# Attention before two gated layers: the last tile's causal mask added to the sums by GpSimd, and a mean's halves in two banks

### What is the reference?

```python
# q, k, v: (4, 8, 576, 64); f: (4, 8, 576)
scores = matmul(q, k.transpose(0, 1, 3, 2)) / sqrt(64)
cum = cumsum(log(clip(f, 1e-4, 1.0)), axis=-1)
decay = cum[:, :, :, None] - cum[:, :, None, :]
scores = where(causal, -1e9, scores + decay)      # causal: keys behind the query
attn = exp(scores - max(scores)); attn = attn / (sum(attn) + 1e-9)
x = matmul(attn, v)                               # then (2304, 512)
xn = x / sqrt(mean(x * x, axis=-1) + 1e-6) * rms_g
h = (silu(xn @ w_gate) * (xn @ w_val)) @ w_out    # d_ff 1536
g = silu(h @ w_in)                                # second layer, d_ff 2048
return g @ w_out2
```

### What was edited?

From pair 1 on, the last tile's mask is no product any more. GpSimd waits for the pair's `cum_t` and adds `mask_tail` to its last 64 columns, behind the four selects on `cum_b`; VectorE's `shift` of that tile waits for this addition instead of for the transfer. The two halves of the early mean go to bank 5 and bank 4, are multiplied one behind the other before the last tile's scores, and are taken by VectorE and ScalarE, one half each; the counts of the semaphores follow.

```diff
-        first_mean_view = banks[:, 5, QB:QB + TT // 2]
+        def first_mean_view(half):
+            return banks[:, 5 - half, QB:QB + TT // 2]
...
                                             compare_op=ALU.is_ge, fill=MASK, base=0, pattern=[[0, 2], [-1, P]],
                                             channel_multiplier=1).then_inc(masked, 1)
+                pool.wait_ge(cum_t_in[p % 2], 32 * (p // 2 + p % 2))
+                last = cum_t[:, p % 2, SEQ - REST:]
+                nc.gpsimd.tensor_tensor(last, last, mask_tail[:, :], ALU.add).then_inc(masked, 1)
...
+            def take_first_mean(t):                                  # ScalarE
+                nc.scalar.activation(norm_tmp(0, 0)[:, t * TT + TT // 2:(t + 1) * TT], first_mean_view(1), ACT.Copy, bias=RMS_EPS
+                                     ).then_inc(mean_out, 1)
...
                     take_out(p - 1, 3)
+                    if p in MEAN_PAIRS:
+                        act.wait_ge(mean_done, MEAN_PAIRS.index(p) + 1)
                     take_out(p - 1, "rest")
+                if p in MEAN_PAIRS:
+                    take_first_mean(MEAN_PAIRS.index(p))
...
-                elif p > 0 and s < TAIL:
-                    dve.wait_ge(masked, NFULL * (p - 1) + s // 2 + 1)
-                elif p == 0:
+                elif p > 0:
+                    dve.wait_ge(masked, GROUPS * (p - 1) + s // 2 + 1)
+                else:
                     dve.wait_ge(cum_taken, 5)
-                else:
-                    dve.wait_ge(cum_t_in[p % 2], 32 * (p // 2 + p % 2))
...
-            def take_first_mean(t, half):                            # VectorE
-                dve.wait_ge((half_mean_done, mean_done)[half], t + 1)
-                at = t * TT + half * TT // 2
-                nc.vector.tensor_scalar(norm_tmp(0, 0)[:, at:at + TT // 2], first_mean_view, RMS_EPS, None, ALU.add
-                                        ).then_inc((half_mean_out, mean_out)[half], 1)
+            def take_first_mean(t):
+                dve.wait_ge(mean_done, t + 1)
+                nc.vector.tensor_scalar(norm_tmp(0, 0)[:, t * TT:t * TT + TT // 2], first_mean_view(0), RMS_EPS, None, ALU.add
+                                        ).then_inc(mean_out, 1)
...
-                        dve.wait_ge(half_mean_done, MEAN_PAIRS.index(p) + 1)
+                        dve.wait_ge(mean_done, MEAN_PAIRS.index(p) + 1)
                     take_out(p - 1, "rest")
                 if p in MEAN_PAIRS:
-                    take_first_mean(MEAN_PAIRS.index(p), 0)
+                    take_first_mean(MEAN_PAIRS.index(p))
...
-                if p in MEAN_PAIRS:
-                    dve.wait_ge(rows_out, 2 * p)
-                    take_first_mean(MEAN_PAIRS.index(p), 1)
...
-                        nc.tensor.matmul(dst, hi[:, query], lo[:, keys], start=False, stop=(half == 0))
-                    nc.tensor.matmul(banks[:, bank + 1, HALF - REST:HALF], ident_bf, mask_tail[:, :],
-                                     start=False, stop=True).then_inc(scored, 1)
+                        last = nc.tensor.matmul(dst, hi[:, query], lo[:, keys], start=False, stop=(half == 0 or p > 0))
+                    if p == 0:
+                        last = nc.tensor.matmul(banks[:, bank + 1, HALF - REST:HALF], ident_bf, mask_tail[:, :],
+                                                start=False, stop=True)
+                    last.then_inc(scored, 1)
...
                     rows_taken(p - 1)
-                    if p in MEAN_PAIRS:
-                        pe.wait_ge(mean_out, MEAN_PAIRS.index(p) + 1)
...
-            def first_mean(t, half):
+            def first_mean(t):
                 pe.wait_ge(mean_w_made, 1)
                 pe.wait_ge(sq_step, sums_ready(t))
-                if half:
-                    pe.wait_ge(half_mean_out, t + 1)
-                at = t * TT + half * TT // 2
-                cols = slice(at, at + TT // 2)
-                nc.tensor.matmul(first_mean_view, f32(mean_w[:, :]), norm_tmp(0, 0)[:, cols], start=True, stop=True
-                                 ).then_inc((half_mean_done, mean_done)[half], 1)
+                for half in range(2):
+                    at = t * TT + half * TT // 2
+                    last = nc.tensor.matmul(first_mean_view(half), f32(mean_w[:, :]), norm_tmp(0, 0)[:, at:at + TT // 2],
+                                            start=True, stop=True)
+                last.then_inc(mean_done, 1)
...
                 if p in MEAN_PAIRS:
-                    first_mean(MEAN_PAIRS.index(p), 0)
+                    first_mean(MEAN_PAIRS.index(p))
                 scores(p, 4)
                 if p in MEAN_PAIRS:
-                    first_mean(MEAN_PAIRS.index(p), 1)
+                    pe.wait_ge(mean_out, 2 * MEAN_PAIRS.index(p) + 2)
                 row_factors(p - 1)
```

More of the change, by code:

```diff
@@ L362, in build @@
         early_step = sem("early_step")
-        half_mean_done = sem("half_mean_done")
-        half_mean_out = sem("half_mean_out")
         rows_out = sem("rows_out")
@@ L999, in row_scales @@
                     nc.scalar.activation(to, from_bank, ACT.Copy).then_inc(rows_out, 1)
+            def take_first_mean(t):
+                nc.scalar.activation(norm_tmp(0, 0)[:, t * TT + TT // 2:(t + 1) * TT], first_mean_view(1), ACT.Copy, bias=RMS_EPS
+                                     ).then_inc(mean_out, 1)
             def guess_log(span):
-                act.wait_ge(mean_out, 2 * span + 2)
+                act.wait_ge(mean_out, 2 * span + 4)
                 nc.scalar.activation(norm_tmp(span, 1), norm_tmp(span, 0), ACT.Ln).then_inc(ln_done, 1)
@@ L1906, in product_read @@
                 if m == "mean":
-                    pe.wait_ge(mean_out, 2 * (span_of(HALF_OF[n]) + 1) + u + 1)
+                    pe.wait_ge(mean_out, 2 * (span_of(HALF_OF[n]) + 2) + u + 1)
                     return
```

### Where does the old version spend its time?

How to read it: one execution, slowest core, us unless ns; L and a number is a source line. 1 busy time by engine, 2 the same in 40 slices (tenths; PEclk the granted TensorE clock), 3 DMA queues, 4 the chain that set the end, 5 groups by cost and what they waited for, 6 DMA issues and landing times.

```text
span 964.8 us, 17011 instructions
## 1 busy us (share of the span) xinstructions
PE 951.0 (99%) x6207; PEld 880.6 (91%) x6207; DVE 638.2 (66%) x1227; ACT 447.8 (46%) x988; POOL 336.1 (35%) x306
## 2 busy tenths in 40 slices
PE   8999999999999999999999999999999999999998
PEld 5777777999999999999999999989889898898996
DVE  7898897888677796787862896606837068370541
ACT  6888987444344243443342452515516145162441
POOL 6787786216014634243342352121211302112022
PEclk9999999999999999999999999999999999999999
DMA  7777775587358567567576675450464505734112
GB/s 190 231 212 204 197 219 186 223 308 275 122 199 302 204 257 287 194 248 284 208 283 229 251 246 202 180 213 16 192 251 175 192 27 197 262 151 161 82 43 88
DMA packets 74146, 192.72 MB, mean 200 GB/s; under 512 B 8464, under 2 KB 38928, under 8 KB 67920
## 3 DMA queue, kind: packets, MB, share of 16 engines
q1 hardware_dynamic: 74064, 191.64, 56.1%
HBM read 150.12 MB, written 41.49 MB: 199 GB/s over the span
## 4 chain that ended last, share of the span: by engine, by line
PE 85%; DVE 0%; issue 0%; ACT 0%; DVEq 0%
PE banks L1882 21%; PE banks L1883 21%; PE banks L1884 21%; PE banks L2014 7%; PE banks L2015 7%; PE banks L2013 7%; PE banks L1824 1%; PE banks L1791 0%; PE banks L1726 0%; PE banks L1804 0%; DVE scratch L1574 0%; PE banks L1739 0%; PE banks L1990 0%; PE banks L1989 0%; DVE x_sb L1594 0%
## 5 line engine op out<-in xcount | busy, mean ns | idle before, releaser
L1882 PE MATMUL banks<-xb,wu 128*128 128x384 f32 x864 | 289.0, 334 | 0.0
L1884 PE MATMUL banks<-xb,wu 128*128 128x384 f32 x864 | 288.7, 334 | 0.0
L1883 PE MATMUL banks<-xb,wu 128*128 128x384 f32 x864 | 288.6, 334 | 0.0
L861 POOL TENSOR_TENSOR wd<-stage_d,wd 128x512 fp32r<-128x512 f32 x84 | 119.1, 1424 | 469.0 <-ACT wd L1075 469.0
L1882 PEld LDWEIGHTS banks<-xb,wu 128*128 128x128 f32 x864 | 162.2, 188 | 0.4
L1883 PEld LDWEIGHTS banks<-xb,wu 128*128 128x128 f32 x864 | 162.2, 188 | 0.2
L1884 PEld LDWEIGHTS banks<-xb,wu 128*128 128x128 f32 x864 | 162.2, 188 | 0.0
L1159 ACT ACTIVATE scratch<-scratch 128x384 f32<-128x384 f32 x144 | 75.3, 523 | 113.2 <-DVE scratch L1532 51.4
L1168 ACT ACTIVATE hid_main<-scratch 128x384 fp32r<-128x384 f32 x144 | 72.2, 517 | 117.6 <-DVE scratch L1574 117.6
L1075 ACT ACTIVATE wd<-stage_d 128x512 fp32r<-128x512 f32 x84 | 51.7, 630 | 141.3 <-PE banks L2015 100.3
L1581 DVE TENSOR_TENSOR hid_main<-scratch,hid_main 128x384 fp32r<-128x384 f32 x144 | 88.3, 627 | 40.6 <-ACT hid_main L1168 36.3
(11 more groups left out here) (183 smaller groups left out, 1651.7 us busy)
## 6 DMA issues: line engine op xcount, KB each, us to landing
wu<-kept SPq DMA_DIRECT2D x48, 1792.0 KB, 10.0
stage_d<-w SPq DMA_DIRECT2D x84, 256.0 KB, 3.0
kept<-ws SPq DMA_DIRECT2D x14, 1024.0 KB, 5.2
kept<-wu SPq DMA_DIRECT2D x12, 768.0 KB, 4.0
qk_raw<-qk_t SPq DMA_DIRECT2D x14, 576.0 KB, 3.5
cum_b<-cum_dram SPq DMA_DIRECT2D x30, 256.0 KB, 4.5
kept<-xb SPq DMA_DIRECT2D x6, 1024.0 KB, 5.3
kept<-ws SPq DMA_DIRECT2D x8, 768.0 KB, 6.4
```

Source lines behind the costliest of these rows:

```text
L861: nc.gpsimd.tensor_tensor(wd[:, d % 2, 1, :], stage_d[:, d % 2, :], f32(wd[:, d % 2, 0, :]), ALU.subtract).then_inc(wd_split, 1)
L1882: nc.tensor.matmul(dst, w_hi_part, m_hi, start=start, stop=False)
L1883: nc.tensor.matmul(dst, w_hi_part, m_lo, start=False, stop=False)
L1884: return nc.tensor.matmul(dst, w_lo_part, m_hi, start=False, stop=stop)
```

### How long did it take before?

| | before |
|---|---|
| median of 3 runs | 964.34 us |
| lowest to highest | 964.27 to 965.1 us |
| profiled execution, its own time | 966.5 us |
| profiled execution, its span | 964.8 us |
| TensorE busy | 951.0 us (99%) |
| VectorE busy | 638.2 us (66%) |
| ScalarE busy | 447.8 us (46%) |
| GpSimd busy | 336.1 us (35%) |
| mean granted TensorE clock | 0.998 of full speed |

### What happened to the run time?

The edit hardly moved the run time (+0.3%).

| | before | after |
|---|---|---|
| median | 964.34 us (9 runs, 964.2 to 965.87) | 967.66 us (9 runs, 965.86 to 968.59) |
| ratio | | 1.003, 95% interval 1.0021 to 1.0038 |
| profiled execution: own time, span | 966.5, 964.8 us | 967.39, 965.7 us |
| TensorE busy, instructions | 951.0 us, 6207 | 952.1 us, 6192 |
| GpSimd busy, instructions | 336.1 us, 306 | 341.0 us, 321 |

The kernel became 3.3 us slower, where 1.4 us less was forecast. The fifteen products are gone and TensorE is busy longer than before. The profiled execution of before, at 966.5 us, took longer than any of its nine timed runs, so the two traces differ by less than the medians do.

The account below looks back on a forecast made before the run. In attention, TensorE, nearly always busy, and VectorE take turns, so removing TensorE work shortens each round. Sum: 1.8 - 0.3 - 0.1 = 1.4 us less, 962.9 us, range 961.5 to 964.4 us.

Parts of the forecast that it names:

- Each removed product: Attention, pairs 1 to 15: each mask product costs TensorE 0.13 us; counted for 14 pairs, 1.8 us saved.
- The late start: Start: GpSimd waits for the first cum_t before making constants and factors TensorE uses at 22.55 us; 0.3 us charged.
- The slack of 2.8 us: Start: GpSimd's work ended at 19.8 us, TensorE used it at 22.55 us; the cum_t wait about uses this up.
- The clock: Start: TensorE's idle time at pair 0's factors costs it granted clock too; counted only in the slower case, chance 0.08.
- The strongest way to the other side: Start: late constants delay pair 0's factors by over 2 us, idle TensorE loses clock; about 966.5 us, slower 0.08.
- GpSimd was to hide the additions: Attention: 15 additions of 128x64, some 0.45 us each, fit in GpSimd's 21.4 us wait for VectorE's rounding.
- The mean's halves: Two pairs: same products, 0.35 us moved twice from VectorE to ScalarE, last rows' copies wait longer; 0.1 us charged together.
- What attention gains, the end was to keep: After attention TensorE runs without a gap, so the gain made in attention is kept.

### Why was the prediction wrong?

The forecast was 962.9 us, 1.4 us faster; measured was 967.66 us, 3.3 us slower (ratio 1.003, 1.0021 to 1.0038), outside the range.

The main cause is the place of one wait. GpSimd works its program in order, and the change puts the wait for the transfer of pair 1's `cum_t` ahead of the late constants and of pair 0's row factors, which need nothing of it. With pair 1's addition moved behind those factors, and all else of the change kept, the kernel took 964.87 us, ratio 1.0006 (0.9996 to 1.0016). On the same chip, with that addition in its place and the mask products kept beside the additions, it took 966.16 us. With the kernel before made to wait at the same place for a transfer that lands later still, it took 972.31 us, ratio 1.0086 (1.0072 to 1.01).

The traces bear this out. The row factors of pair 1 start at 32.17 to 32.86 us in the three that have this wait and the addition ahead of pair 0's factors (the changed kernel twice, and with the products back), and TensorE stands for those factors in each of them, for 0.98 to 2.26 us. In the three without the wait they start at 29.02 to 31.40 us, and TensorE does not stand for them. A part of this is the clock, which in one trace of either group was low already ahead of this place.

Step by step:

- **Each removed product was to save 0.13 us of TensorE, 1.8 us in all. Wrong, and this is the step that made a gain out of nothing.** The distance of 0.13 us between two starts was read as cost, without asking what the next instruction waited for. It waits for VectorE's copy of the last rows out of the banks that it writes: in the trace of before the copy ended at 115.82 us and the row factors started at 115.97 us; without the product the copy ended at 116.59 us and they started at 116.73 us. The distance from the last score product to them stayed 0.26 us, and a round without other waits stayed at 8.85 us. With the product put back beside the addition, the kernel took 966.16 us (ratio 1.0019), not more than the changed kernel's 1.003. From pair 1's row factors to pair 15's the three traces without the products took 131.8 to 132.9 us, and the five with them 131.2 to 132.7 us. The idle time that the removed product leaves is labelled "issue" in the profile (3.4 us in 13 rounds, 0.3 us in 2 before), so no row of waits named VectorE; the end of its copy did. A distance between two starts tells the cost of the first only where the second waits for nothing else.
- **The late start was to cost 0.3 us. Too small, by a factor of four in one measurement and of about ten in another:** the wait alone cost 1.2 us in the kernel before, and the changed kernel, with nothing saved against it, lost 3.3 us. Two errors. The slack of 2.8 us was taken from one execution in which TensorE itself was late, with a granted clock of 0.76 from 20 to 25 us; in an execution at full clock the row factors were due 1.2 us earlier (21.36 us with only the mean's part changed) or 2.4 us earlier (20.16 us with the addition moved). And the transfer of `cum_t`, issued from 13.78 us on, kept GpSimd until 20.50 us, 6.7 us and not the 5 to 6 us that were counted on, so that its work behind it ended at 23.62 us instead of 19.77 us. In a pair of traces that reached this point together (19.84 and 19.83 us), the changed kernel started the row factors 2.23 us later than the one with the addition moved.
- **The clock stood only in the way to the other side, at 8%. It took part in two of the three traces with the wait and the additions.** In the second trace of the changed kernel TensorE stood still for 2.26 us; the granted clock was 0.75 from 20 to 25 us and 0.91 from 25 to 30 us, where the kernel without the wait had 1.00 in both, and the round took 10.47 instead of 8.86 us, 1.6 us more. With the products put back it stood for 1.91 us, with the same clock and a round of 10.48 us. In the first trace of the changed kernel it stood for 0.98 us, the clock behind that was 1.00, and the round took 8.87 us; there the clock had been low ahead of the gap, 0.78 from 15 to 20 us. The Trainium skill tells of the mechanism (TensorE: Matmul & The Clock Gate, What's actually happening): the slow clock is the resting state and activity lifts it. The traces agree in direction, with 0.50 from 25 to 30 us behind a gap of 4.35 us and 1.00 behind no gap, but the last section has two executions with the same activity and a different clock.
- **The strongest way to the other side, a start over 2 us late and the clock behind it, was put at 966.5 us. Right in kind, too small in size.** It described the chain of events that the traces show. In that second trace the two came to 2.2 + 1.6 = 3.8 us at pair 1's row factors, and the median rose by 3.3 us.
- **GpSimd was to hide the additions. Not contradicted.** They take 0.31 us each, and its wait for VectorE shrank from 21.4 to 17.2 us. With fourteen of them in place and only the first moved, the time could not be told from that of before. Up to 0.16% would still fit into that interval; the rounds scatter too much from trace to trace to say more.
- **The mean's halves were to cost 0.1 us. Not contradicted:** with their part of the change alone the kernel took 964.24 us, ratio 1.0002 (0.9992 to 1.0012), which cannot tell 0.1 us from nothing.
- **What attention gains, the end was to keep. Right, for a loss:** from pair 15's row factors (165.03 and 164.14 us) to the end it is 800.7 us in the first traces of both kernels, and 800.6 to 800.8 us in five others. The second trace of the changed kernel is the exception, with 802.3 us: TensorE waited there for VectorE in the layers, 0.7 us in two waits.

What stays open is the size. The same wait put alone into the kernel before cost 1.2 us (ratio 1.0013, 1.0003 to 1.0024), not 3.3 us, and on the same chip the kernel with the first addition in its place lost 1.3 us against the one with it moved. The 3.3 us of the changed kernel, and the 4.2 us of its second measurement on another chip (ratio 1.0038), were not measured beside these. In the profiled execution of the wait alone the clock had fallen before the row factors (0.73 from 15 to 20 us) and TensorE came so late that it did not wait. How often either case occurs was not measured, since only one or two executions of each kernel have a trace. Whether the chip, the scatter of the start or the missing product makes the other 2 us was not separated. So it is shown that the place of the wait costs time, and that moving it leaves no loss beyond 0.16%; its exact share of the 3.3 us is not.

### What carries over to other kernels?

Before a distance between two starts is booked as the cost of the first instruction, look up when everything that the second one waits for has ended: a cheap instruction in front of a wait is often free. A new wait on an engine that runs in order is paid by all that stands behind it; put it behind what others are waiting for, and read the slack at the start from an execution at full clock. A gap on TensorE early in a kernel may have to be booked with a slower clock behind it, in one trace here 1.6 us on top of 2.2 us, though behind a gap of 0.98 us there was none.

### What did the runs show of the hardware?

The same first 25 us come out differently from one execution to the next. In the profiled execution of before the granted clock was 0.90 from 15 to 20 us and 0.76 from 20 to 25 us; in that of the kernel with only the mean's part changed, whose program is the same up to there, it was 1.00 throughout. TensorE was busy 2.93 and 2.92 of the 5 us from 15 to 20 us in the two. Pair 0's row factors started at 22.55 and 21.36 us, and the spans were 964.8 and 962.2 us. So a clock loss at the start that one trace shows may be absent in the next run of the same instructions. It goes with 1.2 of the 2.6 us between these two spans; the rest arises in later rounds.
